# Fused attention, mixture of experts and FFN on one core: own place for the third head's k and q, the first head split in another order, the sums of x on GpSimd, new order of the attention, one FFN copy moved

### Which function is being tuned?

```python
def _attn_ref(q, k, v, proj):                 # q, k, v: (2, 8, 768, 64), proj: (64, 6)
    q_bits = einsum('bhsd,dk->bhsk', q, proj) > 0
    k_bits = einsum('bhsd,dk->bhsk', k, proj) > 0
    mask = q_bucket[:, :, :, None] == k_bucket[:, :, None, :]   # bucket: the 6 bits as a number
    scores = where(mask, q @ k.T / sqrt(D), -1e9)
    scores = scores - max(scores, axis=-1)
    attn = exp(scores); attn = attn / (sum(attn, axis=-1) + 1e-9)
    return attn @ v

def _moe_ref(x, domain_probs, w1, w2):        # x: (1536, 512), w1: (4, 512, 1024), w2: (4, 1024, 512)
    p = domain_probs / (domain_probs.sum(-1) + 1e-9)
    return sum(p[:, e:e + 1] * (maximum(x @ w1[e], 0) @ w2[e]) for e in range(4))

def _moe2_ref(x, w_in, w_out):                # w_in: (512, 2048), w_out: (2048, 512)
    h = x @ w_in
    g = where(h >= 1, h, where(h <= -1, 0, (h + 1) ** 2 / 4))
    return g @ w_out

out = _moe2_ref(_moe_ref(tokens_by_model(_attn_ref(q, k, v, proj)), ...), ...)
```

### What was edited?

The third head (h = 2) loads its k and q into tiles of the first unit's second weights (`w2_raw`, `w2_hi`), which are loaded later, and so waits for no move of the second head; the fourth head's load waits for the moves of the second. In the first head VectorE splits the second half of q (GpSimd did), the matmuls with q no longer wait for k, and the mask bits stand ahead of the second head's low part. GpSimd makes the four sums of x of the first batch in the midst of the second batch's attention, into `w1_sums` and `w1_raw`, where VectorE made them at its end; GpSimd also takes three of the seven `x_lo`. The sum of the gates moves to GpSimd. In the FFN the copy of the first factor goes ahead of the last tile's relu and square. Nearly all lags are new.

```diff
 LAGS = {
...
-        "find_max": [0.3, 0.3, 0.27, 0.3, 0.3, 0.3],
-        "exponentiate": [0.95, 1.14, 1.14, 1.25, 1.14, 1.14],
-        "normalise": [3.89, 3.74, 3.99, 3.89, 2.89, 4.14],
-        "load_qk": -10.68,
-        "scale_k": -10.99,
-        "low_qk": [-9.96, -9.78],
-        "move_high": -6.69,
-        "move_low": -5.77,
-        "second_head": [-1.57, -1.57, -1.57, -1.57, -1.57, -1.57, -1.57, -0.77, -0.77, -0.77, -0.77, -0.77],
-        "third_head": [0, 0.63, 0.63, 0.63, 0.63, 0.63, 0.63, 0, 0, 0, 0, -0.25],
-        "project": [-3.66, -2.48],
-        "mask_bits": [-3.57, -1.68],
-        "split_weights": [34, 36, 38, 44, 46, 48, 52, 54, 56, 58, 60, 62, 64, 66],
-        "split_second": [70, 74, 78, 82],
-        "sum_x": [96.5, 96.6, 96.7, 96.8],
-        "high_x": [96.6, 97.2, 97.4, 97.6, 97.8, 98.2, 98.4],
-        "low_x": [96.9, 97.5, 97.7, 97.9, 98.1, 98.5, 98.7],
-        "product": [98, 98.5, 99, 99.5, 100, 100.5, 101, 105.2, 105.4, 105.6, 105.8, 106, 106.2, 106.4],
...
+        "find_max": [0.3, 0.09, 0.42, 0.08, 0.3, 0.15],
+        "exponentiate": [1.33, 0.89, 1.21, 0.79, 1.21, 1.21],
+        "normalise": [4.46, 3.46, 3.45, 3.78, 3.6, 2.88],
+        "load_qk": -9.95,
+        "scale_k": -10.19,
+        "low_qk": [-10.12, -9.5],
+        "move_high": -7.69,
+        "move_low": -6.17,
+        "experts": [-4.78, -4.3, -0.67],
+        "first_head": [-0.05, -0.05, -1.68, -3.16, -2.49],
+        "second_head": [-1.9, -1.9, -1.9, -1.9, -2.03, -1.9, -1.9, -1.1, -1.27, -1.1, -2.27, -1.1],
+        "third_head": [-6.15, -3.61, -4.78, -6.21, -6.62, -3.53, -4.05, 0, 0, 0, 0, -0.25],
+        "project": [-3.86, -2.74],
+        "mask_bits": [-3.43, -1.88],
+        "split_weights": [29.23, 30.81, 30.98, 38.58, 40.36, 43.24, 47.0, 48.86, 50.86, 52.86, 54.86, 56.86, 58.86, 59.22],
+        "split_second": [73.14, 76.98, 85.09, 86.01],
+        "sum_x": [62.5, 69.76, 76.32, 80.03],
+        "high_x": [97.24, 97.7, 97.99, 98.19, 98.39, 98.79, 99.05],
+        "low_x": [97.24, 97.84, 98.04, 98.24, 98.44, 98.57, 99.04],
+        "product": [98, 98.85, 99, 99.5, 100.49, 100.5, 101.82, 105.2, 105.4, 105.6, 105.8, 106, 106.2, 106.4],
+        "low_qk_1": [-4.86, -4.76],
...
-            later = {1: LAGS["second_head"], 2: LAGS["third_head"]}.get(h, 12 * [0])
+            later = {0: 7 * [0] + LAGS["first_head"], 1: LAGS["second_head"], 2: LAGS["third_head"]}.get(h, 12 * [0])
             if h > 0:
                 for n, stage in enumerate(("load_qk", "scale_k", "high_qk", "move_high", "move_low")):
                     at(t + LAGS[stage] + later[n], stage, h)
                 for half in range(2):
-                    at(t + LAGS["low_qk"][half] + later[5 + half], "low_qk", h, half)
+                    at(LAGS["low_qk_1"][half] if h == 1 else t + LAGS["low_qk"][half] + later[5 + half], "low_qk", h, half)
...
-        at(1.6, "normalise_experts")
+        for stage, time in zip(("sum_experts", "invert_experts", "normalise_experts"), LAGS["experts"]):
+            at(time, stage)
...
+    X_LOW_ON_GPSIMD = (1, 3, 5)
-                 if stage in ("normalise", "find_unmatched", "low_v", "split_weights", "split_second")
+                 if stage in ("normalise", "find_unmatched", "low_v", "split_weights", "split_second", "sum_x")
+                 or stage == "low_x" and key[0] in X_LOW_ON_GPSIMD
...
+        def held(h):
+
+            if h == 2:
+                return (tile[:].rearrange("p t n -> p (t n)")[:, 0:S] for tile in (w2_raw, w2_hi))
+            return kq_raw[:], kq_hi[:]
+
+        def held_by(h):
+
+            return h - 2 if h == 3 else h - 1
...
+        def sum_terms(r, n):
+
+            b = r % BATCHES
+            if n == 0:
+                return b_block(b, 0, 1), b_block(b, 0, 0)
+            if n == 1:
+                return b_block(b, 1, 1), b_block(b, 0, 1)
+            if n == 2:
+                return b_block(b, 1, 1), x_sum(r, 0)
+            return b_block(b, 1, 0), x_sum(r, 2)
+
+        def x_low_made(r, k):
+
+            if r == 0 and k in X_LOW_ON_GPSIMD:
+                return first_x_low, X_LOW_ON_GPSIMD.index(k) + 1
+            later = [i for i in X_LOW_ON_GPSIMD if r > 0 or i < k]
+            return x_low_done, FACTORS * r + k + 1 - len(later)
+
         def a_raw(m, k):
...
-                return x_first[:, {sum_: k for k, sum_ in B_SUM.items()}[n], :, :]
+                size = HK * HALF
+                held = (w1_sums[:].rearrange("p s t n -> p (s t n)") if n < 2 else w1_raw[:].rearrange("p t n -> p (t n)"))
+                return held[:, size * (n % 2):size * (n % 2) + size].rearrange("p (t n) -> p t n", t=HK)
...
-                    if h > 1:
-                        e.wait_ge(low_moved[(h - 1) % 2], moved(h - 1))
-                    e.dma_start(kq_raw[TOP, :], kT[h]).then_inc(kq_loaded, 16)
-                    e.dma_start(kq_raw[BOTTOM, :], qT[h]).then_inc(kq_loaded, 16)
+                    if h > 2:
+                        e.wait_ge(low_moved[held_by(h) % 2], moved(held_by(h)))
+                    raw, _ = held(h)
+                    loaded = third_kq_loaded if h == 2 else kq_loaded
+                    e.dma_start(raw[TOP, :], kT[h]).then_inc(loaded, 16)
...
+                        if t == 0:
+
+                            for done in (high_moved, low_moved, mask_moved):
+                                e.wait_ge(done[0], moved(2))
...
+                if s == 1:
+
+                    for k in (1, 5):
+                        e.wait_ge(*x_low_made(0, k))
...
-                        e.wait_ge(first_k_bottom, half + 1)
-                        e.wait_ge(first_k_low, half + 1)
-                        e.wait_ge(second_q_low if half else first_q_low, 1)
+                        e.wait_ge(first_q_low, half + 1)
...
+                        if (h, n) == (0, 2):
+                            e.wait_ge(first_k_bottom, half + 1)
+                            e.wait_ge(first_k_low, half + 1)
...
+            def first_low_q(half):
+                part = q_ops[BOTTOM, 0, columns(half)]
+                e.wait_ge(first_q_high, half + 1)
+                e.tensor_tensor(part, first_raw[BOTTOM, 0, columns(half)], part.bitcast(F32), ALU.subtract).then_inc(first_q_low, 1)
...
-                    if r == 0:
-                        e.wait_ge(scored, STEPS)
-                        e.wait_ge(assembled, 2 * BATCH_HEADS)
-                    elif r < BATCHES:
...
+                    if half == 1:
+                        first_low_q(half)
...
-                        e.wait_ge(first_q_high, 1)
-                        e.tensor_tensor(q_ops[BOTTOM, 0, cols], raw_q[BOTTOM], q_ops[BOTTOM, 0, cols].bitcast(F32),
-                                        ALU.subtract).then_inc(first_q_low, 1)
-                elif stage == "normalise_experts":
-                    e.wait_ge(p_loaded, 16)
-                    e.tensor_reduce(p_sum[:], p_raw[:], AXES.X, ALU.add).then_inc(p_normal_done, 1)
-                    e.wait_ge(p_normal_done, 1)
-                    e.tensor_scalar(p_sum[:], p_sum[:], 1e-9, None, ALU.add).then_inc(p_normal_done, 1)
-                    e.wait_ge(p_normal_done, 2)
-                    e.reciprocal(p_inverse[:], p_sum[:]).then_inc(p_normal_done, 1)
-                    e.wait_ge(p_normal_done, 3)
-                    for n in range(EXPERTS):
-                        e.tensor_tensor(p_normal[:, n, :], p_raw[:, :, n], p_inverse[:], ALU.mult).then_inc(p_normal_done, 1)
+                        first_low_q(half)
+                elif stage == "invert_experts":
+                    e.wait_ge(p_summed, EXPERTS)
+                    e.reciprocal(p_inverse[:], p_sum[:]).then_inc(p_inverted, 1)
                 elif stage == "low_qk" and key[0] == 1:
                     cols = columns(key[1])
                     e.wait_ge(kq_high_done, 1)
...
-                    square(s, m, n)
                     if (m, n) == (0, 3):
                         copy_first(s, 1)
+                    square(s, m, n)
...
-                    e.wait_ge(kq_loaded, 32 * h)
+                    if h == 2:
+                        e.wait_ge(third_kq_loaded, 32)
+                    else:
+                        e.wait_ge(kq_loaded, 32 * (h if h < 2 else h - 1))
                     if h == 1:
                         e.wait_ge(setup_done, 5)
-                    else:
-                        e.wait_ge(high_moved[(h - 1) % 2], moved(h - 1))
-                        e.wait_ge(mask_moved[(h - 1) % 2], moved(h - 1))
-                    e.activation(kq_hi[:], kq_raw[:], ACT.Copy, scale=kq_scale[:]).then_inc(kq_high_done, 1)
+                    elif h > 2:
+                        e.wait_ge(high_moved[held_by(h) % 2], moved(held_by(h)))
+                        e.wait_ge(mask_moved[held_by(h) % 2], moved(held_by(h)))
+                    raw, high = held(h)
...
+            def first_sum_x(n):
+                if n == 0:
+
+                    e.wait_ge(w1_low_done, PAIRS * FACTORS)
```

(118 more changed lines are left out.)

42 lines of the change are left out of this document (10 added, 32 removed).

### What did one profiled run look like?

The page is one execution under the profiler, slowest core; times in us unless marked ns, Lnnn a source line. Parts: engine busy times, 40 slices in busy tenths (PEclk is TensorE's granted clock), DMA queues, the critical chain, the costliest instruction groups (busy, mean ns, idle before and its releaser), DMA issues.

```text
span 1019.8 us, 16739 instructions
## 1 busy us (share of the span) xinstructions
PE 985.2 (97%) x5600; PEld 947.8 (93%) x5600; DVE 722.7 (71%) x1203; ACT 561.9 (55%) x1266; POOL 737.9 (72%) x813
## 2 busy tenths in 40 slices
PE   5999999998999999999999999999998999999998
PEld 4899999997999999999999999999996888888987
DVE  5899999999665556657866555666685657876664
ACT  4798999997333323433524333243365555765553
POOL 2778899975148766679765787666979678787782
PEclk9899999999999999999999999999999999999999
DMA  5644555420421122220142211222112221122301
GB/s 143 178 127 128 134 143 142 130 54 1 145 84 64 29 75 83 84 83 15 70 144 84 83 43 41 83 84 83 44 41 83 83 84 42 42 84 83 128 17 63
DMA packets 41973, 85.35 MB, mean 84 GB/s; under 512 B 4384, under 2 KB 7072, under 8 KB 41888
## 3 DMA queue, kind: packets, MB, share of 16 engines
q1 hardware_dynamic: 41568, 83.89, 26.7%
q10 hardware_dynamic: 320, 0.39, 0.1%
HBM read 63.40 MB, written 3.17 MB: 65 GB/s over the span
## 4 chain that ended last, share of the span: by engine, by line
PE 80%; DVE 5%; POOL 5%; ACT 5%; issue 2%; DMA 2%; SPq 1%; ACTq 0%; DVEq 0%
PE psum L619 36%; PE psum L588 28%; PE psum L687 6%; PE psum L674 5%; PE psum L660 2%; PE psum L662 2%; POOL w_lo L1103 2%; DVE probsT_lo L901 2%; PE psum L641 2%; DVE row_negmax L892 1%; POOL x L1122 1%; ACT g_tmp L993 1%; DMA kq_raw<-in_qT 1%; POOL w_lo L1107 1%; ACT x_hi L971 1%
## 5 line engine op out<-in xcount | busy, mean ns | idle before, releaser
L588 PE MATMUL psum<-x_hi,w_hi 128*128 128x384 f32 x672 | 225.9, 336 | 4.4 <-ACT a_b L975 3.9
L588 PE MATMUL psum<-x_lo,w_hi 128*128 128x384 f32 x672 | 224.8, 335 | 0.0
L588 PE MATMUL psum<-x_hi,w_lo 128*128 128x384 f32 x672 | 224.7, 334 | 0.0
L1103 POOL TENSOR_TENSOR w_lo<-w_sums,w_hi 128x256 fp32r<-128x256 f32 x192 | 148.7, 780 | 60.4 <-ACT w_hi L954 60.4
L1103 POOL TENSOR_TENSOR w_lo<-w_raw,w_hi 128x256 fp32r<-128x256 f32 x144 | 117.5, 816 | 103.2 <-ACT w_hi L954 103.1
L619 PE MATMUL psum<-h_hi,w_hi 128*128 128x384 f32 x512 | 171.1, 334 | 1.3 <-POOL w_lo L1107 1.3
L619 PE MATMUL psum<-h_lo,w_hi 128*128 128x384 f32 x512 | 171.0, 334 | 0.0
L619 PE MATMUL psum<-h_hi,w_lo 128*128 128x384 f32 x512 | 171.0, 334 | 0.0
L975 ACT ACTIVATE a_b<-psum 128x384 f32<-128x384 f32 x48 | 23.4, 487 | 204.3 <-PE psum L588 204.3
L588 PEld LDWEIGHTS psum<-x_hi,w_hi 128*128 128x128 f32 x672 | 126.3, 188 | 7.0 <-issue 6.0
L1107 POOL TENSOR_TENSOR w_lo<-w_raw,w_hi 128x512 fp32r<-128x512 f32 x96 | 121.3, 1300 | 8.4 <-ACT w_hi L961 8.4
(11 more groups left out here) (89 smaller groups left out, 2164.1 us busy)
## 6 DMA issues: line engine op xcount, KB each, us to landing
w_raw<-in_w SPq DMA_DIRECT2D x30, 1024.0 KB, 5.1
w_raw<-in_w_in SPq DMA_DIRECT2D x8, 1024.0 KB, 5.0
w_raw<-in_w_out SPq DMA_DIRECT2D x8, 1024.0 KB, 5.1
v_raw<-in_v SPq DMA_DIRECT2D x16, 192.0 KB, 2.4
gate<-gate_dram SPq DMA_DIRECT2D x2, 1536.0 KB, 7.2
out<-x SPq DMA_DIRECT2D x12, 256.0 KB, 4.2
kq_raw<-in_kT SPq DMA_DIRECT2D x15, 192.0 KB, 3.1
kq_raw<-in_qT SPq DMA_DIRECT2D x15, 192.0 KB, 3.3
```

The lines of the kernel that those rows point to most:

```text
L588: done = e.matmul(psum[:, bank, 0:HALF], left, right, start=t == 0 and n == 0, stop=t == HK - 1 and n == 2)
L1103: e.tensor_tensor(w1_lo[:, m, k, :, :], a_raw(m, k), w1_hi[:, m, k, :, :].bitcast(F32), ALU.subtract).then_inc(w1_low_done, 1)
```

### What were the times without the change?

| | us |
|---|---|
| median of 3 runs (lowest, highest) | 1021.59 (1021.07, 1023.76) |
| profiled execution, its own time | 1021.59 |
| its span | 1019.8 |
| TensorE (PE) busy | 985.2 (97%) |
| PE busy in 0 to 40 us, clock 0.91 | 25.75 of 40 |
| PE busy in 40 to 220 us, clock 1.00 | 179.14 of 180 |
| PE busy in 220 to 238 us, clock 1.00 | 17.31 of 18 |
| PE busy in 238 to 262 us, clock 0.93 | 18.53 of 24 |
| PE busy in 262 to 1020 us, clock 1.00 | 744.45 of 758 |
| GpSimd (POOL) busy in 60 to 220 us | 140.55 of 160 |
| VectorE (DVE) busy in 60 to 220 us | 154.59 of 160 |

### What did the forecast say?

TensorE, busy 97% of the span, was taken as the bound, leaving only its idle time and some clock to win. 4 + 4 + 3.5 - 1 = 10.5 us gave 1011 us, between 1005 and 1016.5 us.

### What happened to the run time?

Run time went down by 0.58%.

The changed kernel took 1015.93 us (median of 4 runs, 1015.23 to 1017.49) against 1022.33 us for the kernel before (4 runs, 1021.07 to 1023.76). The ratio is 0.9942 with a 95% interval of 0.9927 to 0.9956: about 5.9 us faster. The profiled execution spans 1014.2 us in place of 1019.8. The predicted range reached up to 1016.5 us, so the time lies inside it by 0.6 us.

What follows compares the result with a forecast made beforehand.

Steps and rivals of the forecast that it cites:

- The end of the attention: 238 to 262 us: VectorE's sums of x, ahead of the assembling PE waits 6.4 us for, now lie earlier; 4 us gained.
- The prediction's fear: Attention: GpSimd's sums delay normalising, its three low parts hold back first products; 14 us lost, about 1024 us; slower 0.05.
- GpSimd in the middle: Middle of the attention, 150 to 220 us: sums of x add about 8 us to GpSimd; 1 us taken off.
- The start: 0 to 40 us: earlier first scores and mostly the third head's own tiles cut waits for exponentials; 4 us gained.
- The first scores: Start: mask bits first and q split on VectorE bring the first scores about 1 us forward.
- The FFN copy: FFN: ScalarE's copy ahead of a relu and a square ends seven PE waits of 3.9 us; 3.5 us gained.

### Why was the prediction right in kind and high in size?

**What the measured gain is made of.** The main cause is the end of the attention. From the 28th of 32 assemblings to the issue of the gates' load the kernel before took 29.79 us and the changed one 25.98, 3.81 us of the 5.6 us by which the span fell; four more executions with the changed end took 25.93 to 25.99 us, and another one with the old end 30.85. Of this the four sums of x make the larger part: with them alone put back on VectorE at the end, that stretch took 28.64 us. By the times that kernel was 2.1 us slower than the changed one (ratio 0.9963, interval 0.995 to 0.9975, against 0.9942, 0.9927 to 0.9956), which by itself is hardly clear of noise. The second cause is the FFN copy, worth 2.0 us (ratio 0.9981, 0.9972 to 0.999) when it alone was moved.

**The end of the attention: 4 us predicted, 3.81 measured.** The predicted mechanism was that VectorE's sums of x stand ahead of the assembling for which PE waited 6.4 us. That wait fell to 1.2 us, but the sums account for a part of it only: with them alone put back it was 2.3 us. They also held up the first product, for which PE then stood 2.44 us, and behind these waits the clock fell: over that stretch it was 0.94 before, 1.00 in the changed kernel and 0.94 with the sums back. In sum the sums are worth 2.66 us of the 3.81; the other 1.15 us belong to the new order and the three low parts on GpSimd, which were not told apart, and which the prediction had not counted as a gain. That 4 us came so close is in part luck. The prediction's fear that the three low parts on GpSimd would hold back the first products came true on a small scale: they took 1.83 to 2.52 us each, and two products stood 0.40 and 1.47 us until one of them had ended. The normalising beside them got faster. This is GpSimd's list in the kernel before, first from 60 to 220 us and then from 234 to 252 us (line, operation, count, busy us and mean ns, idle before):

```profile
L1180 POOL TENSOR_SCALAR probs<-probs,row_weight,row_even 128x768 f32<-128x768 f32 x69 | 68.5, 997 | 5.7 <-DVE row_weight L897 3.6
...
L1180 POOL TENSOR_SCALAR probs<-probs,row_weight,row_even 128x768 f32<-128x768 f32 x5 | 11.4, 2290 | 3.4 <-DVE row_weight L897 3.4
```

and in the changed kernel from 234 to 252 us:

```profile
L1256 POOL TENSOR_SCALAR probs<-probs,row_weight,row_even 128x768 f32<-128x768 f32 x6 | 8.2, 1373 | 3.9 <-DVE row_weight L943 3.9
L1169 POOL TENSOR_TENSOR x_lo<-w_raw,x_hi 128x768 fp32r<-128x768 f32 x2 | 3.7, 1834 | 0.0
L1169 POOL TENSOR_TENSOR x_lo<-x,x_hi 128x768 fp32r<-128x768 f32 x1 | 2.5, 2524 | 0.0
```

A normalisation took 997 ns in the middle of the attention, 2290 ns beside VectorE's sums and low parts, and 1373 ns with fewer of these beside it; with the sums alone put back it took 1786 ns. The Trainium skill says, in "SBUF — State Buffer", "Who interferes with whom", that a VectorE instruction with two inputs in SBUF contends with a GpSimd instruction that reads SBUF. The trace agrees: the sums and low parts are of that form.

**GpSimd in the middle: 1 us off predicted, 0.97 measured.** The four sums took 7.5 us of GpSimd (8 predicted). From the first assembling to the 28th the changed kernel took 190.58 us and the one before 189.61; with the sums back on VectorE it was 189.92, so 0.66 us is theirs and the rest the new order's. The 1 us had been meant for the sums alone, so this match too is partly luck; over five executions with the sums on GpSimd the middle took 190.37 to 191.11 us.

**The start: 4 us predicted, 1.27 measured. This step was the most mis-sized.** The prediction took nearly the whole 4.6 us that PE waited for the exponentials as gained. But 2.5 us of them stayed, and a new wait of 0.9 us for the second head's moves joined them. That wait was 0.7 us with the own place undone, so the own place isn't its cause, and its cause stays open. With the own place alone undone the first assembling came 1.5 to 2.0 us later than in the five executions that keep it (43.72 against 41.74 to 42.24), so by this one execution the place itself is worth 1.5 to 2 us at that moment and not 4. With the load of the first v put first, ScalarE's wait for it went and PE's wait for the moves rose to 1.7 us: the start stayed. The first scores, expected 1 us earlier, came 0.18 us earlier (12.63 in place of 12.81 us), since the second head's low part still ran ahead of the mask rows and a reciprocal that waits for GpSimd joined it. The worth of the whole start stays open between about 0 and 1.3 us: two executions of the start before put the first assembling at 43.31 and 42.11 us, against 42.04 in the changed kernel.

**The FFN copy: 3.5 us predicted, 1.50 measured.** The seven waits of 3.9 us went, as said. In the first FFN unit, though, PE doesn't wait for the copy in the end but for GpSimd, so an earlier PE only waits longer there: 4.87 us in place of 4.4. That part of the 3.5 us could not be gained. The rest differs from execution to execution. Behind that wait PE was granted its lower level (0.50 of full clock, 1.2 GHz) for some 6 us, where it had been 2 to 4 us before, so that the same 72 matmuls took 19.52 us and not 17.94; but five other kernels with a wait of 4.9 us took 17.98 to 19.47 us, so the longer wait isn't shown to be the reason for the 1.6 us. Without these 72 the FFN's rest gained 225.86 - 222.78 = 3.1 us, and 2.7 us in the kernel in which the copy alone was moved; with them the FFN gained 1.4 to 3.1 us in six executions. With transposes put into that wait the 72 matmuls took 16.58 us at a clock of 1.00, which shows that the idle time brings the low clock. The Trainium skill states in "TensorE: Matmul & The Clock Gate", "What's actually happening", that an idle TensorE falls to 1.2 GHz; the trace agrees for this wait (0.50 behind 4.87 us of idle).

**The sum.** Predicted were 4 + 4 + 3.5 - 1 = 10.5 us; measured in the span 1.27 + 3.81 + 1.50 - 0.97 = 5.6 us. The signs of the end, the middle and the FFN were right; that of the start agrees, but isn't clear of the spread between executions. The two terms that were too big, the start and the FFN copy, counted a named wait as time gained without asking which wait comes next.

### What carries over to other kernels?

A wait in the list is gained only as far as the next engine or transfer lets it: before counting it, find what the same engine would wait for next (here GpSimd's low part in the FFN, and the transfers at the start). Long work that is ready early should leave an in-order queue at the point where that queue feeds the matmuls; here the sums on GpSimd cost 0.66 us in the middle and brought 2.66 us at the end. An idle stretch of TensorE can have a second price behind it, the clock: 40 transposes in an idle stretch of 4.9 us brought the 72 matmuls behind it from 19.52 to 16.58 us, though in the measured time (ratio 0.9934 against 0.9942) this isn't clear of noise. And one execution is a weak measure of a short stretch: the same start differed by 1.2 us between two executions.

### What did the runs show of the hardware that was not expected?

Behind a wait of the same length, 4.9 us, the length of the low clock differs from execution to execution: the 72 matmuls took 17.98, 18.09, 18.50, 18.64, 19.47 and 19.52 us in six profiled executions of six programs that all wait 4.9 us there. At the start 24 + 14 + 4 extra matmuls on zeros didn't keep the clock up: it was 0.75 and 0.50 from 12 to 20 us, while another execution without them had 1.00 in both windows. They left TensorE idle for part of the time (busy 2.36 of 4 us from 8 to 12 us and 2.70 of 4 from 12 to 16). No run here explains that.
